# Attention output products issued per half of the output tokens: 64 stationary columns each, on partitions 0-63 and 64-127 of one bank

## The chip, the cores and the metric

The kernel runs on one core of one Trainium2 chip. The metric is the device time of one execution in microseconds (us); three runs of the kernel before gave 456.74, 456.89 and 459.79, median 456.89.

## What is computed

Three layers follow one another: a gated linear attention, an MLP that mixes tokens and then channels, and a mixture of eight experts in which a token keeps the expert of its predecessor unless its gate says otherwise. The change touches the first.

```python
# q, k, v, alpha: (2, 8, 768, 48)
for t in range(S):
    state = alpha[:, :, t, :, None] * state + einsum('bhd,bhe->bhde', k[:, :, t], v[:, :, t])
    y[:, :, t] = einsum('bhd,bhde->bhe', q[:, :, t], state)
x = y as (B, S, 384)
u = x + token_mix(x);  x = u + relu(u @ w_ch1) @ w_ch2
out = p[e] * (relu(x @ w1[e]) @ w2[e])      # e chosen for each token
```

## The kernel before

The attention works on 12 chunks of 128 tokens (`NU`), six for each of the two batch entries, with all 8 heads in a chunk as 4 pairs of heads (`NP`). A head's 48 columns are padded to 64, so that a pair fills 128 partitions. A chunk n has three steps on PE, in an order that `schedule()` writes out once for all engines:

- A: transposes of alpha, k and q (L1279). From them ACT and DVE make the running products of alpha (`later`, L1011, and `upto`, L1017, two scans on DVE), and with these the scaled `kn` and `qn`.
- B: transposes of `kn` (L1291) and the scores, `kn` times `qn` (L1299). The two heads of a pair lie on partitions 0-63 and 64-127 of both operands and go to banks 3 and 4; each product uses 64 rows of the array. DVE masks the scores into `ms` (L1036), one tile for each head of the pair.
- C: `kt` times v (L1315), from which DVE makes the new `state` (L1049) and POOL the `faded` state of the next chunk (L776); then the output products, which the change touches. For each pair of heads these are one product with `qn` stationary and 96 columns of `faded` moving (L1326), and for each head of the pair one with `ms` stationary and 48 columns of v moving (L1330). They add up in one bank, 128 tokens on the 128 partitions. The last one raises `y_ok`.

`y_ok` lets ACT copy the bank into `xt_hi` (L857); DVE then writes the rest, `xt_lo` (L1078). On ACT's queue the copies of token weights, `wt_hi` (L861), stand behind `xt_hi` in the first chunks; POOL makes `wt_lo` from them (L744), and on POOL's queue `faded` of the next chunk can stand behind a `wt_lo`. SP's loads of v for chunk n+3 wait for `y_ok` of chunk n too.

The first six chunks run alone, one after another, with A of chunk n+2, B of chunk n+1 and C of chunk n in one round. The last six are spread among the products of the channel MLP of the first batch entry (L1216 to L1218, three for each fp32 product, of two rounded halves), on the same PE queue. After them come the second batch entry's MLP and the experts, which need all chunks.

A matrix product of plain fp32 stands in the trace as two records on PE and two weight loads on PEld: a chunk's L1326 are 4 products and 8 records, its L1330 are 8 products and 16 records. The tiles named `vb`, `kt`, `qn`, `ms` are double or triple buffers. `HW` is 64, `DH` 48, `W2` 96.

## Time and profile before

| | |
|---|---|
| time of the profiled execution | 458.34 us |
| its span, first to last instruction | 456.5 us |
| median of the three timed runs | 456.89 us |
| PE busy | 436.4 us (96%), 2986 records |
| PE weight loads busy | 420.4 us (92%) |
| DVE / ACT / POOL busy | 271.0 (59%) / 164.2 (36%) / 78.6 us (17%) |
| granted clock of TensorE, mean | 0.992 |
| L1330, 192 records | 27.4 us busy |
| L1326, 96 records | 20.1 us busy |

PE's records overlap: a record's duration holds its way through the array, and the next one starts long before it ends. What a group of products costs is therefore read from the starts of records, not from their durations. PEld's records, the weight loads, overlap in the same way.

### The profile page before, as it was taken

To read this page: it belongs to the slowest core of one execution; us is meant where nothing else is said; L and a number is where in the kernel's file an instruction comes from. 1 tells how busy PE (TensorE), PEld (TensorE's weight loads), DVE (VectorE), ACT (ScalarE), POOL (GpSimd) and SP (SyncE) were. 2 spreads that over 40 slices of the span, in tenths; PEclk is the share of its full clock that TensorE was granted. 3 is DMA by queue.
4 is the path that set the end of the run, shared out by engine and by line. 5 is a ranking of instruction groups with operands and counts; after the bars stand their busy time and mean duration, and the time that the engine had idled before them with its cause. 6 is when DMAs were issued, how large, how long until landed. Compare 5 with 4: busy or idle time off the path is not lost.

```text
span 456.5 us, 7587 instructions
## 1 busy us (share of the span) xinstructions
PE 436.4 (96%) x2986; PEld 420.4 (92%) x2986; DVE 271.0 (59%) x533; ACT 164.2 (36%) x323; POOL 78.6 (17%) x119
## 2 busy tenths in 40 slices
PE   4999899999999999999999999999999999999992
PEld 3998899999999989999999999988889999999992
DVE  6878743647557363255487676653379676586420
ACT  2223143222314121154335454132377365474310
POOL 3024230020203000203122200023112211212101
PEclk9999999999999999999999999899999999999998
DMA  9999933303442301961040210013979367460001
GB/s 147 210 230 280 227 51 121 54 19 114 61 125 32 105 1 42 394 224 52 1 153 11 97 36 1 1 52 114 338 279 331 129 250 279 113 245 27 17 16 37
DMA packets 75915, 57.26 MB, mean 125 GB/s; under 512 B 52170, under 2 KB 71414, under 8 KB 75872
## 3 DMA queue, kind: packets, MB, share of 16 engines
q1 hardware_dynamic: 74080, 51.96, 41.0%
q0 software_dynamic: 1792, 4.73, 2.8%
q8 instruction: 26, 0.43, 0.4%
q14 instruction: 17, 0.14, 0.1%
HBM read 48.79 MB, written 8.68 MB: 126 GB/s over the span
## 4 chain that ended last, share of the span: by engine, by line
PE 88%; DVE 5%; issue 1%; DMA 1%; ACT 1%; POOL 1%; SPq 1%; DVEq 0%; POOLq 0%
PE bank L1216 23%; PE bank L1217 22%; PE bank L1218 22%; PE bank L1330 4%; PE bank L1279 3%; PE bank L1299 3%; PE bank L1326 2%; PE bank L1315 2%; PE bank L1417 2%; PE bank L1374 1%; PE bank L1235 1%; DMA qb<-in_q 1%; PE bank L1291 1%; PE bank L1252 1%; DVE upto L1017 1%
## 5 line engine op out<-in xcount | busy, mean ns | idle before, releaser
L980 DVE TENSOR_TENSOR expert_lo<-raw_expert,expert_hi 128x512 fp32r<-128x512 f32 x96 | 64.6, 705 | 0.0
L900 ACT CAST expert_hi<-raw_expert 128x512 fp32r<-128x512 f32 x96 | 54.6, 621 | 2.8 <-DMA raw_expert<-in_moe_w 2.8
L1091 DVE SCALAR_TENSOR_TENSOR hc_lo<-bank,hc_hi 128x384 fp32r<-128x384 f32 x48 | 26.6, 554 | 46.1 <-ACT hc_hi L885 46.0
L885 ACT ACTIVATE hc_hi<-bank 128x384 fp32r<-128x384 f32 x48 | 23.5, 491 | 83.6 <-PE bank L1218 82.9
L1216 PE MATMUL bank<-ut_hi,wc_hi 128*128 128x384 f32 x144 | 50.1, 348 | 1.0 <-DVE vt L1100 1.0
L1216 PE MATMUL bank<-hc_hi,wc_hi 128*128 128x384 f32 x144 | 49.2, 342 | 0.0
L1218 PE MATMUL bank<-ut_hi,wc_lo 128*128 128x384 f32 x144 | 48.6, 338 | 0.0
L1217 PE MATMUL bank<-ut_lo,wc_hi 128*128 128x384 f32 x144 | 48.6, 338 | 0.0
L1217 PE MATMUL bank<-hc_lo,wc_hi 128*128 128x384 f32 x144 | 48.3, 335 | 0.0
L1218 PE MATMUL bank<-hc_hi,wc_lo 128*128 128x384 f32 x144 | 48.3, 335 | 0.0
L1216 PE MATMUL bank<-expert_hi,hT_hi 128*128 128x384 f32 x128 | 44.7, 349 | 0.1
L1217 PE MATMUL bank<-expert_lo,hT_hi 128*128 128x384 f32 x128 | 43.3, 339 | 0.0
L1218 PE MATMUL bank<-expert_hi,hT_lo 128*128 128x384 f32 x128 | 43.3, 338 | 0.0
L1100 DVE TENSOR_TENSOR vt<-bank,vt 128x384 f32<-128x384 f32 x48 | 26.0, 553 | 25.1 <-PE bank L1218 24.9
L1216 PE MATMUL bank<-xT_hi,expert_hi 128*128 128x256 f32 x144 | 40.4, 280 | 0.0
L1218 PE MATMUL bank<-xT_hi,expert_lo 128*128 128x256 f32 x144 | 40.4, 280 | 0.0
L1217 PE MATMUL bank<-xT_lo,expert_hi 128*128 128x256 f32 x144 | 40.3, 280 | 0.0
L757 POOL DMA_INDIRECT out_y<-y_out,dest x16 | 17.4, 1085 | 90.2 <-DVE y_out L1000 90.1
L910 ACT ACTIVATE hT_hi<-bank 128x512 fp32r<-128x512 f32 x24 | 14.4, 599 | 46.5 <-PE bank L1218 46.5
L1216 PEld LDWEIGHTS bank<-ut_hi,wc_hi 128*128 128x128 f32 x144 | 27.5, 191 | 1.9 <-DVE vt L1100 1.4
L1000 DVE TENSOR_SCALAR y_out<-bank,gate 128x384 f32<-128x384 f32 x16 | 9.9, 618 | 30.4 <-PE bank L1218 30.4
L1217 PEld LDWEIGHTS bank<-ut_lo,wc_hi 128*128 128x128 f32 x144 | 27.5, 191 | 0.0
(192 smaller groups left out, 979.8 us busy)
## 6 DMA issues: line engine op xcount, KB each, us to landing
raw_expert<-in_moe_w SPq DMA_DIRECT2D x16, 1536.0 KB, 10.8
route_sb<-in_moe_w_ch SPq DMA_DIRECT2D x10, 576.0 KB, 5.2
raw_late<-in_moe_w_ch SPq DMA_DIRECT2D x6, 576.0 KB, 4.6
xg<-sorted_rows SPq DMA_DIRECT2D x14, 193.0 KB, 4.0
ab<-in_alpha SPq DMA_DIRECT2D x12, 192.0 KB, 5.4
kb<-in_k SPq DMA_DIRECT2D x12, 192.0 KB, 5.0
qb<-in_q SPq DMA_DIRECT2D x12, 192.0 KB, 5.0
vb<-in_v SPq DMA_DIRECT2D x12, 192.0 KB, 4.7
```

Source lines behind the costliest of these rows:

```text
L757: g.indirect_dma_start(out_rows, bass.IndirectOffsetOnAxis(ap=dest[:, u % 4:u % 4 + 1].bitcast(U32), axis=0), y_out[u % 2], None, bounds_c ...
L885: a.activation(hc[0][:, s[3], :], src[:, 0:TW], ACT.Relu).then_inc(mix_hi, 1)
L900: a.copy(hi, whole).then_inc(e_hi, 1)
L910: a.activation(hT[0][:, pair * 512:(pair + 1) * 512], pair_bank(pair)[:, :], ACT.Relu).then_inc(hhi_ok, 1)
L980: ins = d.tensor_tensor(lo, whole, hi.bitcast(F32), ALU.subtract)
L1091: ins = d.scalar_tensor_tensor(lo, src, 0.0, hi.bitcast(F32), ALU.max, ALU.subtract)
L1100: d.tensor_tensor(tt, group_bank(g)[:, 0:TW], tt, ALU.add).then_inc(mix_dve, 1)
L1216: mm(dst, left[0], right[0], start=start, stop=False)
L1217: mm(dst, left[0], right[1], start=False, stop=False)
L1218: return mm(dst, left[1], right[0], start=False, stop=stop)
L1279: last = tr(bank[bk][:, p * P:(p + 1) * P], src[n % 2][:, p * P:(p + 1) * P], ident[:])
L1330: last = mm(yb[:, h * DH:(h + 1) * DH], ms[n % 2][j][:, p * P:(p + 1) * P], vv[:, h * DH:(h + 1) * DH], start=False, stop=j == 1)
```

## The change

Each output product is issued twice, once for tokens 0-63 and once for tokens 64-127 of the chunk: the stationary operand is cut to 64 of its 128 columns, the output goes to partitions 0-63 or 64-127 of the same bank, and the moving operand is the same in both. In the built program the two halves carry a tile of 128 rows and 64 columns, at column 0 and at column 64. Waits, buffers and the other engines' programs are as before. A chunk's output products go from 12 to 24.

```diff
                     for p in range(NP):
-                        mm(yb[:, p * W2:(p + 1) * W2], qn[n % 3][:, p * P:(p + 1) * P],
-                           faded[:, p * W2:(p + 1) * W2], start=True, stop=False)
+                        for half in range(2):
+                            rows, at = slice(half * HW, (half + 1) * HW), p * P + half * HW
+                            mm(yb[rows, p * W2:(p + 1) * W2], qn[n % 3][:, at:at + HW],
+                               faded[:, p * W2:(p + 1) * W2], start=True, stop=False)
                         for j in range(2):
                             h = 2 * p + j
-                            last = mm(yb[:, h * DH:(h + 1) * DH], ms[n % 2][j][:, p * P:(p + 1) * P],
-                                      vv[:, h * DH:(h + 1) * DH], start=False, stop=j == 1)
+                            for half in range(2):
+                                rows, at = slice(half * HW, (half + 1) * HW), p * P + half * HW
+                                last = mm(yb[rows, h * DH:(h + 1) * DH], ms[n % 2][j][:, at:at + HW],
+                                          vv[:, h * DH:(h + 1) * DH], start=False, stop=j == 1)
                     last.then_inc(y_ok, 1)
```

On PE, in the first chunk, the program before has these rows from the last product ahead of the output products on (an output's partitions x columns; x4 is four alike; one pair of heads and the start of the next):

```order
L1315 MATMUL bank<-vb_55,kt_83 128x96 x4
L1326 MATMUL bank<-faded,qn_65 128x96
L1330 MATMUL bank<-vb_55,ms_68 128x48
L1330 MATMUL bank<-vb_55,ms_69 128x48
L1326 MATMUL bank<-faded,qn_65 128x96
```

and the changed one these:

```order
L1315 MATMUL bank<-vb_55,kt_83 128x96 x4
L1328 MATMUL bank<-faded,qn_65 64x96 x2
L1334 MATMUL bank<-vb_55,ms_68 64x48 x2
L1334 MATMUL bank<-vb_55,ms_69 64x48 x2
L1328 MATMUL bank<-faded,qn_65 64x96 x2
```

Each output product has become two neighbours of half the partitions and the same columns; nothing else stands between them. On PE in the ninth chunk, among the channel MLP, the end of the output products and what follows was

```order
L1326 MATMUL bank<-faded,qn_67 128x96
L1330 MATMUL bank<-vb_57,ms_68 128x48
L1330 MATMUL bank<-vb_57,ms_69 128x48
L1216 MATMUL bank<-hc_hi,wc_1_hi 128x384
L1217 MATMUL bank<-hc_lo,wc_1_hi 128x384
```

and is now

```order
L1328 MATMUL bank<-faded,qn_67 64x96 x2
L1334 MATMUL bank<-vb_57,ms_68 64x48 x2
L1334 MATMUL bank<-vb_57,ms_69 64x48 x2
L1216 MATMUL bank<-hc_hi,wc_1_hi 128x384
L1217 MATMUL bank<-hc_lo,wc_1_hi 128x384
```

so the products of the MLP follow the output products directly, as before, and no step has changed its place on any engine.

## Rows read from the trace of the kernel before

**Rows 1.** The page: PE's busy time, and engines' shares of the chain that ended last.

```profile
PE 436.4 (96%) x2986; PEld 420.4 (92%) x2986; DVE 271.0 (59%) x533; ACT 164.2 (36%) x323; POOL 78.6 (17%) x119
PE 88%; DVE 5%; issue 1%; DMA 1%; ACT 1%; POOL 1%; SPq 1%; DVEq 0%; POOLq 0%
```

**Rows 2.** Windows, six late chunks: length, then busy PE, PEld, DVE, ACT, POOL, clock.

```profile
74.00:176.00 102.00, 100.96 (x719) 98.58 (x718) 57.95 (x104) 25.68 (x50) 12.22 (x8) 1.00 0.27 59
```

**Rows 3.** Timeline of PE, second chunk: start us, length us, line, out<-in, stationary rows*columns, records.

```profile
23.14 0.60 PE L1291 MATMUL bank<-ident,kn 128*128 128x128 f32 x4
23.67 1.16 PE L1299 MATMUL bank<-qn,kn 64*128 64x128 f32 x16
24.76 1.13 PE L1315 MATMUL bank<-vb,kt 128*128 128x96 f32 x8
25.73 0.39 PE L1326 MATMUL bank<-faded,qn 128*128 128x96 f32 x2
25.95 0.57 PE L1330 MATMUL bank<-vb,ms 128*128 128x48 f32 x4
...
28.37 0.40 PE L1279 MATMUL bank<-ident,ab 128*128 128x128 f32 x2
```

**Rows 4.** Timeline of PE, ninth chunk: first output product, first product behind them.

```profile
114.92 0.39 PE L1326 MATMUL bank<-faded,qn 128*128 128x96 f32 x2
...
117.54 0.42 PE L1216 MATMUL bank<-hc_hi,wc_hi 128*128 128x384 f32 x1
```

**Rows 5.** Lines L1330, L1426: weight loads, duration ns min/median/max; 128 columns, then 8.

```profile
L1330 PEld LDWEIGHTS bank<-vb,ms x192: 191/192/193, 19.3 to 176.4; 128*128 128x128 f32 x192
L1426 PEld LDWEIGHTS bank<-ident,route_sb x12: 83/86/88, 202.6 to 303.3; 128*8 128x8 f32 x12
```

**Rows 6.** Timeline of the weight loads, second chunk: L1330's first.

```profile
25.87 0.19 PEld L1330 LDWEIGHTS bank<-vb,ms 128*128 128x128 f32 x1
```

**Rows 7.** Timeline of PE around products of 8 stationary columns, a column tile of 32.

```profile
202.56 0.34 PE L1218 MATMUL bank<-wt_hi,gt_lo 128*128 128x384 f32 x1
202.74 0.49 PE L1426 MATMUL bank<-ident,route_sb 128*8 128x128 f32 x3
203.06 0.49 PE L1434 MATMUL bank<-ident,route_sb 128*8 128x128 f32 x3
203.31 0.31 PE L1374 MATMUL bank<-identr,xt_hi 128*128 128x128 f32 x1
203.45 0.27 PE L1374 MATMUL bank<-identr,xt_lo 128*128 128x128 f32 x1
```

**Rows 8.** Timeline of PE, the smallest products of the kernel.

```profile
334.52 0.35 PE L1450 MATMUL bank<-route_sb 8*17 8x1 f32 x8
334.73 0.24 PE L1453 MATMUL bank<-ident,route_sb 8*1 8x8 f32 x4
```

**Rows 9.** Timeline of PE cut at 23.87 us: score records started by then.

```profile
23.67 0.38 PE L1299 MATMUL bank<-qn,kn 64*128 64x128 f32 x2
```

**Rows 10.** Timeline of DVE: starts of four scans; in brackets idle before, and releaser.

```profile
23.28 1.23 DVE L1011 TENSOR_TENSOR_SCAN later<-aflat,ones_z 128x516 f32<-128x516 f32 x1 [0.21 <-POOL faded L776]
...
31.81 1.23 DVE L1011 TENSOR_TENSOR_SCAN later<-aflat,ones_z 128x516 f32<-128x516 f32 x1 [2.17 <-POOL faded L776]
...
39.60 1.23 DVE L1011 TENSOR_TENSOR_SCAN later<-aflat,ones_z 128x516 f32<-128x516 f32 x1 [1.47 <-POOL faded L776]
...
46.35 1.23 DVE L1011 TENSOR_TENSOR_SCAN later<-aflat,ones_z 128x516 f32<-128x516 f32 x1 [0.43 <-POOL faded L776]
```

**Rows 11.** Timeline of PE, end of the first six chunks.

```profile
51.59 1.16 PE L1299 MATMUL bank<-qn,kn 64*128 64x128 f32 x16 [1.22 <-DVE ms L1036]
52.68 1.13 PE L1315 MATMUL bank<-vb,kt 128*128 128x96 f32 x8
```

**Rows 12.** Line L578 in 41 to 42 us: load of v for chunk 6.

```profile
L578 SPq DMA_DIRECT2D vb<-in_v x1: 1416/1416/1416, 41.2 to 41.2; - x1
...
DMA to landing us min/median/max: 10.1/10.1/10.1
```

## Prediction, made before the run

> **What bounds the kernel now.** The page comes first: PE is busy for 96% of the span and holds 88% of the chain that ended last [rows 1], so time that PE saves can be time saved. Then the windows: while the last six chunks run among the MLP, PE is idle for 1.04 us of 102, at full clock [rows 2]. The first six chunks are looked at apart, because there DVE, POOL and the loads keep pace with PE.
>
> Next, the timeline of PE gives what the change works on. The output products of a chunk take from 25.73 to 28.37 us, 2.64 us for 24 records [rows 3], and 2.62 us among the MLP [rows 4]: **110 ns for a record**. The two records of L1326, 96 columns moving, take 0.22 us from start to start, and four times that leave 1.76 us for L1330's 16 records, 0.11 each with half the columns [rows 3]. So the moving columns don't set the pace. The weight load does: 128 columns for every record. A load of 128 columns lasts 192 ns, one of 8 columns 86 ns [rows 5], which is 0.88 ns a column over a fixed latency; 128 columns make 113 ns, which is the pace.
>
> **What the change adds and removes.** For each chunk 24 records with loads of 128 columns become 48 with loads of 64. By 0.88 ns a column a load then holds its path for 56 ns. Streaming is priced from L1426 and L1434, whose loads are tiny: three records with 128 columns moving take 0.32 us [rows 7], 107 ns or 0.84 ns a column; that makes 81 ns for 96 columns and 40 ns for 48. Issuing is no limit: eight small products start within 0.21 us, 26 ns each [rows 8], so a pair of halves needs 52 ns.
>
> What decides is whether the two halves of a product run side by side. No row shows two column halves at work. The nearest is the scores, the two heads of a pair on two row halves of the array: two records start within the first 0.2 us [rows 9], and 16 take 1.09 us, 68 ns each, for loads of the same 128 columns [rows 3], where full-array records take 110. They differ in one point: the row halves read different partitions, the column halves read all 128 partitions twice over. That is the main doubt.
>
> Bounds for a chunk, then:
> - side by side: a pair costs the larger of its load, streaming and issue, 81 ns for L1326 and 56 ns for L1334; 8 x 81 + 16 x 56 = 1.54 us, **1.10 us less** than 2.64;
> - one after the other: each record costs the larger of 81 or 56, so 16 x 81 + 32 x 56 = 3.09 us, 0.45 more.
>
> Break-even is 2.64 / 24 = 110 ns for a pair. I take the first end: it is what the row halves do.
>
> **Changing the tile.** Each chunk now goes from 128-column work to 64-column work and back. Two rows bound this. Around the row-tiled scores, four transposes at 109 ns would end at 23.58 and L1299 starts at 23.67; its eight pairs at 111 ns would end at 24.56 and L1315 starts at 24.76; L1315's eight at 111 would end at 25.65 and L1326 starts at 25.73 [rows 3]. That is 0.09 + 0.20 + 0.08 = 0.37 us a visit. Around the column-tiled products of 8 columns, the first starts 0.18 us after the product before it, which is the pace of 384 columns, and afterwards the next two start at 203.31 and 203.45, no later than two records at 109 ns from the last one, near 203.28 [rows 7]: nothing. The change makes column tiles, so I take 0 and keep 0.37 as the bound.
> The Trainium skill (TensorEngine Tiling (Array Packing), Key Properties) says that a change of tiling mode drains the engine. The trace agrees for the row tile and shows no such stall at the column tile; by the rule each visit would cost something like the 0.37 us.
>
> **Where the time goes after that.** *Last six chunks.* PE is the limit there [rows 2], and behind the output products come MLP products that don't read them [rows 4]. The whole saving counts: 6 x 1.10 = **6.6 us**. ACT's copy of the bank still has the whole MLP ahead of it as cover; DVE has 44 us of idle time in the 102.
>
> *First six chunks.* They follow a loop over DVE: its scan for a chunk waits for POOL's `faded`. The tightest spacing of scans is 46.35 - 39.60 = 6.75 us; the two before are 7.79 and 8.53, with 1.47 and 2.17 us of waiting for `faded` [rows 10]. There `faded` stands behind `wt_lo` on POOL, that waits for `wt_hi` on ACT, and that stands behind `xt_hi`, which waits for the end of the output products. If these end two and three times 1.10 us earlier, both spacings can shrink to 6.75: 1.78 + 1.04 = 2.8 us by the scan at 39.60. From there to 51.59, where PE waits 1.22 us for DVE's `ms` [rows 11], the loop holds no output product, so those of the fourth and fifth chunk give nothing. Next in line is a load: v of the sixth chunk is issued at 41.2 and takes 10.1 us [rows 12], so L1315 at 52.68 [rows 11] can't start before 51.3. Of the 2.8 us at most 1.4 arrive; the sixth chunk's own products then give 1.10. Sum **2.5 us**, with 1.1 (the loop doesn't move) and 3.9 (the load is earlier too) as bounds.
>
> Everything behind, the MLP and experts with their weight loads, is ordered by PE and moves along. Sum: 6.6 + 2.5 = 9.1 us off the profiled execution's 458.34, so 449.2. Its time is 1.45 above the median of the runs shown; on the median the forecast is 456.89 - 9.1 = **447.8 us**. All times below are on the median.
>
> **The rivals.**
> *Drained tiles.* The halves run side by side, but each visit pays the row tile's 0.37 us: 0.73 saved in a chunk, 6 x 0.73 + 1.4 + 0.73 = 6.5 off, 450.4. For it: the rows around the scores. Against: the rows around the 8 columns.
>
> *One path is shared.* If the loads of the two halves take turns, a pair costs 112 ns and a chunk 24 x 112 = 2.69 us; if only the streams take turns, 8 x 162 + 16 x 81 = 2.59. Either way the time stays, 456.9, and up to 461 with drains. For it: both halves need the same partitions. A third way to the same figure is that loads stop overlapping products: 8 x (81 + 56) + 16 x (56 + 40) = 2.63 us. Against that last one: before, a load over all rows begins at 25.87 [rows 6] while L1326's two records, from 25.73 on for 0.39 us [rows 3], are still in the array.
> The Trainium skill (TensorE: Matmul & The Clock Gate, Part 3, The mechanism) says that a weight load overlaps running products only when its row group differs. Both halves use all row groups, so by that rule this third way would hold and the gain would be nil; the trace disagrees with the rule already before the change.
>
> *Slower: the halves run one after the other.* Place: L1328 and L1334. Price: 3.09 us a chunk, 0.45 more; 12 x 0.45 = 5.4 us, 462.3, and with drains 0.82 x 12 = 9.8, 466.7. It decides as soon as a pair takes over 110 ns. For it: no row of two column tiles at once, and twice the records. Against: the score pairs.
>
> **How the numbers follow.** Side by side without drains 0.56, with drains 0.10, one path shared 0.15, one after the other 0.19. About 1% (4.6 us) is what a measurement of this kernel tells from no change. The first two are faster by more than that, the third within it, the last beyond: faster 0.66, same 0.15, slower 0.19. The likeliest case's own range is 446.3 (6.6 + 3.9 off) to 450.5 (little of the first six chunks, or drains). To leave out no more than 0.2, the whole range takes in the shared path with some drain: 446 to 460.
>
> **What would show it.** Right: 288 more records on PE; L1328 and L1334 in pairs that start within 20 ns, the pairs 55 to 85 ns apart; the products of a chunk in 1.5 to 1.6 us; loads of 64 columns near 135 ns long; PE waiting longer for DVE or a v load near 50 us; the first product behind the ninth chunk's no later than its usual pace. Pairs near 110 ns mean a shared path; records evenly 56 to 81 ns apart mean turns; a gap of 0.1 to 0.2 us at either edge means drains. The forecast would be wrong altogether if the granted clock fell below 1.00 where PE now waits for DVE.

## The result, and the profile after

The changed kernel is about 1% faster: its median is 454.3 us, and the ratio of its runs to those of the kernel before beside it is 0.9904, 95% interval 0.9879 to 0.9930. On the median of the three runs shown, 456.89 us, that is 452.5 us, 4.4 us less where 9.1 were forecast. The sign was right and the size a little under half; the medians of this comparison, 456.9 and 454.3, are only 2.6 us apart. (Runs in which the chip was disturbed are left out of every ratio and of the medians of these comparisons.) The profiled execution took 454.57 us with a span of 452.8, beside 458.34 and 456.5 of before: 3.8 us less.

The page of the changed kernel, busy time and shares of the chain that ended last:

```profile
PE 429.6 (95%) x3274; PEld 411.5 (91%) x3274; DVE 271.3 (60%) x533; ACT 164.6 (36%) x323; POOL 80.5 (18%) x119
PE 84%; DVE 5%; DMA 3%; SPq 2%; issue 2%; ACT 1%; POOL 1%; DVEq 0%; POOLq 0%
```

PE has the 288 records more that were expected, and 6.8 us less of busy time [rows 1]. New in the chain are DMA with 3% and SP's queue with 2%; both had 1%.

The timeline of PE in the second chunk, the rows that answer to [rows 3]:

```profile
23.84 1.13 PE L1315 MATMUL bank<-vb,kt 128*128 128x96 f32 x8
24.91 0.39 PE L1328 MATMUL bank<-faded,qn 128*64 128x96 f32 x4
25.12 0.39 PE L1334 MATMUL bank<-vb,ms 128*64 128x48 f32 x8
25.34 0.35 PE L1328 MATMUL bank<-faded,qn 128*64 128x96 f32 x4
...
25.74 0.35 PE L1328 MATMUL bank<-faded,qn 128*64 128x96 f32 x4
...
26.32 0.39 PE L1334 MATMUL bank<-vb,ms 128*64 128x48 f32 x8
26.64 0.66 PE L1279 MATMUL bank<-ident,ab 128*128 128x128 f32 x4
```

Twelve records for a pair of heads now start within 0.40 us (25.34 to 25.74), where six took 0.66. L1334's eight take 0.22 us, four pairs 54 ns apart on average; record by record the two of a pair start 7 ns apart, and in the steady run the pairs 58. The chunk takes 26.64 - 24.91 = 1.73 us instead of 2.64. Of the 1.73, four pairs of heads are 1.59, and the last group, 26.32 to 26.64, takes 0.32 instead of 0.22: 0.10 is the way out. On the way in, eight records at 111 ns from 23.84 would end at 24.73, and the first output product starts at 24.91: 0.18 late, where before L1326 came 0.08 late [rows 3]. The second pair of the first L1328 is late too: that group takes 0.21 us, the later ones 0.18. The second record behind the chunk starts 0.16 us after the first (26.64 to 26.80 in the same view cut finer), where it was 0.13 before. The edges that are new come to 0.10 + 0.03 + 0.10 + 0.03, about 0.25 us a visit.

The loads of L1334, to be set against [rows 5]: 138 ns instead of 192, as the fixed latency and 0.88 ns a column had it, and the last one starts 6.0 us earlier than before (170.4, 176.4).

```profile
L1334 PEld LDWEIGHTS bank<-vb,ms x384: 137/138/138, 19.3 to 170.4; 128*64 128x64 f32 x192
```

*The first six chunks.* The scans on DVE follow the forecast. The two that answer to the last two of [rows 10]:

```profile
37.01 1.23 DVE L1011 TENSOR_TENSOR_SCAN later<-aflat,ones_z 128x516 f32<-128x516 f32 x1 [0.68 <-POOL faded L776]
43.77 1.23 DVE L1011 TENSOR_TENSOR_SCAN later<-aflat,ones_z 128x516 f32<-128x516 f32 x1 [0.43 <-POOL faded L776]
```

The first of these two stands 2.6 us ahead of its place in [rows 10], 39.60, where the forecast had 2.8, and the next follows at 6.76 us, the tightest spacing of before. Then PE runs into loads. Its timeline from the seventh chunk's transposes of k on:

```profile
42.79 1.09 PE L1279 MATMUL bank<-ident,kb 128*128 128x128 f32 x4 [2.53 <-DMA qb<-in_q]
...
52.23 1.13 PE L1315 MATMUL bank<-vb,kt 128*128 128x96 f32 x8 [0.86 <-DMA vb<-in_v]
...
55.02 0.44 PE L1216 MATMUL bank<-xt_hi,wt_hi 128*128 128x384 f32 x1
```

PE waits 2.53 us for k (k and q share a semaphore), then needs 1.09 us for four transposes that take 0.60 at full clock [rows 3], and later waits 0.86 us for v. Before, there was no wait for a load here at all. The first product of the MLP was at

```profile
56.28 0.42 PE L1216 MATMUL bank<-xt_hi,wt_hi 128*128 128x384 f32 x1
```

so the first six chunks gave 1.26 us, not 2.5. From here to the last record of `ms` times v it is 120.15 us before and 115.41 now: the late six gave 4.74.

*The clock.* Windows of the changed kernel (length, then busy PE, PEld, DVE, ACT, POOL, clock, DMA share, GB/s):

```profile
42.60:46.00 3.40, 3.21 (x16) 2.91 (x18) 2.87 (x5) 0.38 (x1) 0.84 (x1) 0.50 1.06 363
74.00:176.00 102.00, 100.93 (x889) 97.72 (x889) 59.51 (x106) 26.28 (x52) 12.23 (x8) 1.00 0.28 61
192.80:196.20 3.40, 3.40 (x15) 3.40 (x14) 1.10 (x4) 0.86 (x2) 0.00 (x0) 0.50 0.65 226
213.30:216.70 3.40, 3.40 (x13) 3.40 (x13) 1.27 (x8) 1.09 (x4) 0.95 (x1) 0.50 0.02 5
```

and of the kernel before, its only one ahead of the last few us:

```profile
285.40:288.80 3.40, 3.40 (x15) 3.40 (x15) 1.81 (x10) 0.59 (x2) 0.00 (x0) 0.50 0.00 0
```

The late chunks run at full clock as before [rows 2]. But the changed kernel ran three stretches of 3.4 us at half the clock (1.2 GHz for 2.4), the kernel before one. Each costs half its length, 1.7 us at most. In both kernels the clock falls once more at the end, where PE has no work left.

### The profile page after: what moved, and what is told of

It reads as the page before. It is cut to its first block, busy times and chain, and to the rows that moved or that the text cites. A ratio compares the mean times of both kernels' runs of the same rounds, so it can differ in the third digit from the quotient of the medians.

```text
span 452.8 us, 8163 instructions
## 1 busy us (share of the span) xinstructions
PE 429.6 (95%) x3274; PEld 411.5 (91%) x3274; DVE 271.3 (60%) x533; ACT 164.6 (36%) x323; POOL 80.5 (18%) x119
## 4 chain that ended last, share of the span: by engine, by line
PE 84%; DVE 5%; DMA 3%; SPq 2%; issue 2%; ACT 1%; POOL 1%; DVEq 0%; POOLq 0%
PE bank L1216 23%; PE bank L1217 22%; PE bank L1218 22%; DMA vb<-in_v 2%; PE bank L1279 2%; PE bank L1421 2%; PE bank L1299 2%; SPq L574 2%; PE bank L1378 1%; PE bank L1315 1%; PE bank L1334 1%; PE bank L1328 1%; PE bank L1235 1%; DMA qb<-in_q 1%; PE bank L1252 1%
## 5 line engine op out<-in xcount | busy, mean ns | idle before, releaser
L1216 PEld LDWEIGHTS bank<-hc_hi,wc_hi 128*128 128x128 f32 x144 | 27.6, 192 | 0.3
```

The lines of the kernel that those rows point to most:

```text
L1216: mm(dst, left[0], right[0], start=start, stop=False)
```

## The experiments

The time of each kernel that was timed in rounds. "Ratio" is to the kernel before on the same chip; "clock" is the granted clock, median over the runs.

| kernel | median us | ratio, 95% interval | clock | span profiled |
|---|---|---|---|---|
| changed, first time | 454.3 | 0.990 (0.988 to 0.993) | 0.984 | 452.8 |
| a_again, changed once more | 454.2 | 0.992 (0.986 to 0.998) | 0.985 | 452.2 |
| after_ref, changed, a third time | 454.4 | 0.985 (0.979 to 0.991) | 0.985 | 453.7 |
| after_pads | 453.3 | 0.988 (0.981 to 0.995) | 0.984 | 451.3 |
| before_pads | 457.9 | 0.997 (0.992 to 1.002) | 0.991 | 460.7 |
| after_loads | 449.1 | 0.984 (0.978 to 0.990) | 0.994 | 446.2 |
| after_loads_2, the same once more | 453.7 | 0.988 (0.983 to 0.993) | 0.984 | 451.2 |
| before_loads | 457.9 | 1.002 (0.997 to 1.006) | 0.992 | 455.2 |
| kt_halves | 453.9 | 0.988 (0.977 to 1.000) | 0.981 | 451.5 |
| after_wide | 453.5 | 0.982 (0.976 to 0.988) | 0.988 | 451.9 |
| best_loads | 445.8 | 0.971 (0.965 to 0.977) | 0.990 | 444.1 |
| best_wide | 445.9 | 0.968 (0.962 to 0.974) | 0.990 | 443.7 |

The kernel before, beside a_again, had 457.4 us at a clock of 0.993; beside best_loads it had 459.6 at 0.989 and beside after_ref 460.4 at 0.989. A ratio there holds that too, so ratios of different chips can't be set against each other closely.

### Does the wait near 42 us recur? (a_again)

The changed kernel, unedited.

> The changed kernel once more, nothing edited, as the standard for the runs beside it. The first profile has three stretches of half clock, 3.41 us each: at 42.6 us, behind a wait of PE for the load of k (2.5 us), and at 192.8 and 213.3, behind the final transposes of the attention MLP. Theory: each such stretch costs about 1.6 us, the first belongs to the change (PE is early and waits for a load), and the later two fall by chance, as the one at 285 us did in the kernel before. Then this run has the wait and a stretch near 42 us again, while those after 190 us may stand elsewhere or be missing. Rival: column tiles themselves lower the clock; then stretches of half clock lie within or right behind output products, in late chunks too. Ratio to the kernel before 0.988 to 0.993 by both.

In its profile the clock is one half from 42.3 and from 192.5 us, 3.4 us each, and there is no stretch near 213. PE waits 2.5 us for the same k and 1.8 for v. So the wait recurs. The third profile of this kernel (after_ref, below) has it too:

```profile
41.72 0.63 PE L1279 MATMUL bank<-ident,kb 128*128 128x128 f32 x4 [2.25 <-DMA qb<-in_q]
```

but there the transposes behind it run at full clock, and the fall comes at 50.9 us, beside a wait of 2.27 us for v, and lasts 6.8. The waits belong to the changed kernel; where and whether the clock falls behind them varies from one execution to the next. The first product of the MLP was at 55.66 us in a_again and 56.69 in after_ref, so the 1.26 us of the first profile is the best of three.

### What does a change of tile cost? (mixed, half0, plain8)

**mixed** undoes the change for the products with `qn`, so that each pair of heads goes to the narrow tile and back.

```diff
-                        for half in range(2):
-                            rows, at = slice(half * HW, (half + 1) * HW), p * P + half * HW
-                            mm(yb[rows, p * W2:(p + 1) * W2], qn[n % 3][:, at:at + HW],
-                               faded[:, p * W2:(p + 1) * W2], start=True, stop=False)
+                        mm(yb[:, p * W2:(p + 1) * W2], qn[n % 3][:, p * P:(p + 1) * P],
+                           faded[:, p * W2:(p + 1) * W2], start=True, stop=False)
```

> Only the products of ms and v are cut into halves; those of qn and faded are issued whole again, so that the tile changes eight times in a chunk instead of twice. Theory (each change of tile costs about 0.15 us, 0.29 for the way in and out): a chunk's output products take 8 x 111 ns for the whole records, 16 x 56 for the halves and 8 x 0.15 for the changes, 0.89 + 0.90 + 1.2 = 3.0 us from the first to the next step, against 1.73 with all cut. Rival (the edges seen in the changed kernel are the start of a new stream, not the tile): 1.8 to 2.0 us.

Timeline of PE, second chunk:

```profile
26.20 0.39 PE L1326 MATMUL bank<-faded,qn 128*128 128x96 f32 x2
...
26.89 0.46 PE L1326 MATMUL bank<-faded,qn 128*128 128x96 f32 x2
27.28 0.44 PE L1332 MATMUL bank<-vb,ms 128*64 128x48 f32 x8
27.65 0.46 PE L1326 MATMUL bank<-faded,qn 128*128 128x96 f32 x2
...
29.17 0.66 PE L1279 MATMUL bank<-ident,ab 128*128 128x128 f32 x4
```

A chunk takes 2.97 us, more than the 2.64 of before, although L1332's pairs are as near to each other as in the changed kernel. Two records of L1326 take 0.39 us instead of 0.22, eight of L1332 0.37 instead of 0.22. A pair of heads takes 27.65 - 26.89 = 0.76 us, so a round trip to the narrow tile and back costs 0.76 - 0.22 - 0.22 = 0.32. The single execution took 461.95 us. The change of tile is not free.

**half0** leaves out the second half of the tokens in all chunks but the first: 12 narrow products instead of 24 in a chunk.

```diff
-                        for half in range(2):
+                        for half in range(1 if n else 2):
...
-                            for half in range(2):
+                            for half in range(1 if n else 2):
```

> From the second chunk on only the first halves are issued, all at column 0; the second half of the tokens is left out, so the output isn't the reference's. Theory A (any tile of 64 columns pays at its edges): the first output record starts about 0.20 us after the last of kt, and the next step 0.15 us after the last record, as in the changed kernel. Theory B (only the second column position pays): 0.11 and 0.05. In between, 8 records at 81 ns and 16 at 56 ns, 1.5 us, the same as two halves side by side, if a single tile isn't slower than two.

Timeline of PE, second chunk:

```profile
24.46 0.38 PE L1328 MATMUL bank<-faded,qn 128*64 128x96 f32 x2
...
24.89 0.34 PE L1328 MATMUL bank<-faded,qn 128*64 128x96 f32 x2
...
25.29 0.34 PE L1328 MATMUL bank<-faded,qn 128*64 128x96 f32 x2
...
26.18 0.66 PE L1279 MATMUL bank<-ident,ab 128*128 128x128 f32 x4
```

A pair of heads takes 0.40 us and the chunk 1.72 for half of the work: as much as the changed kernel takes for all of it. The second half of the columns costs nothing, and the edges don't depend on a second tile being at work. The single time, 456.18 us, has three half-clock stretches in it and waits of 1.3 to 2.8 us for loads, and was not lower for the work left out.

**plain8** asks why [rows 7] had shown no such cost. There the products of 8 columns are transposes; here they are issued as plain products with the same operands, two records each.

```diff
-                        last = tr(bank[1][0:E, r * P:(r + 1) * P], stay[:, r, :], ident[:])
+                        last = mm(bank[1][0:E, r * P:(r + 1) * P], stay[:, r, :], ident[:], start=True, stop=True)
...
-                        last = tr(bank[2][0:E, r * P:(r + 1) * P], oh[:, r, :], ident[:])
+                        last = mm(bank[2][0:E, r * P:(r + 1) * P], oh[:, r, :], ident[:], start=True, stop=True)
```

> The changed kernel, but the transposes of 8 stationary columns (two lines, in the mixture of experts, three products each at each of four visits) are issued as plain fp32 products with the same operands, two records each, instead of as transposes. It asks why the rows around them showed no cost for the change of tile, the reason for which the prediction took 0. Theory A (a transpose does not pay what a plain product pays at a narrower tile): now the first of them starts 0.1 us or more later than the pace of the product before it, and the next full-width product 0.15 us later than its own pace, 0.25 to 0.35 us a visit over 4 to 8 visits beside 12 more records. Rival B (tiles of 32 columns at the edge are free in either form): the gaps stay at the pace of the neighbours, and only the added records count, under 0.1 us a visit. The whole time moves by less than 3 us either way, so the gaps decide, not the time.

Timeline of PE, the place of [rows 7]:

```profile
203.34 0.34 PE L1218 MATMUL bank<-wt_hi,gt_lo 128*128 128x384 f32 x1
203.61 0.82 PE L1430 MATMUL bank<-ident,route_sb 128*8 128x128 f32 x6
204.27 0.82 PE L1438 MATMUL bank<-ident,route_sb 128*8 128x128 f32 x6
205.02 0.33 PE L1378 MATMUL bank<-identr,xt_hi 128*128 128x128 f32 x1
205.18 0.27 PE L1378 MATMUL bank<-identr,xt_lo 128*128 128x128 f32 x1
```

Now the first starts 0.27 us after the product before it, where 0.18 was the pace; twelve at 110 ns end at 204.93 and the next starts at 205.02, with 0.16 to the one behind it instead of 0.11. That is 0.09 + 0.09 + 0.05 = 0.23 us, at each of the four places to within 0.02. As plain products the 8-column tiles pay; as transposes, with the same shape and the same mark of a narrow tile, they did not. The single time, 461.35 us, holds a wait of 5.1 us for a load of v and says nothing on this.

### Must the halves be neighbours? (blocks)

The same 24 products, all of tokens 0-63 ahead of all of tokens 64-127.

```diff
-                    for p in range(NP):
-                        for half in range(2):
+                    for half in range(2):
+                        for p in range(NP):
...
-                        for j in range(2):
-                            h = 2 * p + j
-                            for half in range(2):
-                                rows, at = slice(half * HW, (half + 1) * HW), p * P + half * HW
+                            for j in range(2):
+                                h = 2 * p + j
...
```

> The changed kernel, but a chunk's output products are written as all 12 products of tokens 0-63 first and then all 12 of tokens 64-127, instead of the two halves of each product as neighbours. Work, tiles, loads and sums are the same. Theory A (the gain comes from two neighbours on different column halves that overlap; each half by itself keeps the pace that one half alone showed, 0.398 us a pair of heads): a chunk's output products take 0.205 to the first, 8 x 0.398 and 0.152 behind the last, about 3.3 us against 1.73; the six late chunks lose 1.6 us each, 9 to 10 us in all, so 463 to 467 us. Rival B (the gain comes from the shorter loads alone, and what stands next to what does not matter): 1.73 us a chunk, no change from the changed kernel, 452 to 457. Rival C (PE's queue runs ahead far enough to mix the blocks): between, 1.8 to 2.5 us a chunk.

Timeline of PE, second chunk, around the change from one half to the other:

```profile
26.10 0.38 PE L1328 MATMUL bank<-faded,qn 128*64 128x96 f32 x2
...
27.51 0.21 PE L1332 MATMUL bank<-vb,ms 128*64 128x48 f32 x1
27.52 0.30 PE L1328 MATMUL bank<-faded,qn 128*64 128x96 f32 x1
27.56 0.28 PE L1332 MATMUL bank<-vb,ms 128*64 128x48 f32 x2
...
29.24 0.66 PE L1279 MATMUL bank<-ident,ab 128*128 128x128 f32 x4
```

3.14 us for a chunk, 0.50 more than before the change, and 463.05 us in the one execution. Only around 27.5 us, where the last products of one half stand next to the first of the other, do the two lines run into each other. So it is the neighbour on the other half that brings the gain, not the shorter load, and the order in the program decides it.

### Where do the waits for k and v come from? (after_pads, before_pads, after_loads, before_loads, after_loads_2)

SP issues all loads in one queue. Its timeline in the changed kernel (DMA-issuing instructions, start and length):

```profile
36.09 0.73 SPq L574 DMA_DIRECT2D kb<-in_k  x1
...
38.96 3.08 SPq L629 DMA_DIRECT2D sorted_rows<-yrow  x1
42.09 1.41 SPq L578 DMA_DIRECT2D vb<-in_v  x1
```

The load of v stands behind two writes of padding for the experts (L627, L629, 3.1 MB together). after_pads and before_pads put these three rounds later, in the changed kernel and in the kernel before.

```diff
-                    if n == 4:
+                    if n == 7:
```

> The changed kernel with the two 3.1 MB writes of padding rows issued seven chunks in instead of four, so that they no longer stand ahead of the loads of k, q and v for the sixth and seventh chunk. Theory (the first six chunks were held by loads): PE no longer waits 2.5 us for k at 40 us and 0.9 us for v at 51, the half clock near 42 us goes, and the first MLP product, at 55.0 us in the changed kernel, comes at 52.5 to 53.5; the whole is 1.5 to 2.5 us faster than the changed kernel. Rival (DVE's loop holds that stretch, loads or not): the MLP starts at 54.5 or later, gain under 0.5 us.

> The kernel before with the same padding writes moved, and nothing of the change. Theory: the loads held only the faster PE, so here the first MLP product stays at 56.0 to 56.3 us and the time within 0.5 us of the kernel before. If the writes held both kernels alike, it is 1.5 us or more faster and the first six chunks' shortfall isn't the change's.

The wait for v was gone, but the time did not move as expected: the first product of the MLP was at 55.34 us, not between 52.5 and 53.5. PE's waits and the clock in after_pads:

```profile
PE bank L1279 <- DMA qb<-in_q: 3.2, 2, 2.2
```

```profile
41.10:47.90 6.80, 5.57 (x32) 5.04 (x33) 6.00 (x11) 0.58 (x1) 0.84 (x1) 0.50 1.24 187
```

k is as late as in the unedited kernel, and the half clock behind its wait lasts twice as long. So v was not alone in holding the sixth chunk back. In before_pads the edit brought nothing (0.997).

The k for which PE waits is issued at 36.09 us, no earlier than before (35.60, by the same view). In SP's program it stands behind the loads of the MLP's first weights and the gate (`load_block(0)` and what follows it, in round 3). after_loads and before_loads move those two rounds later as well.

```diff
-                    if n == 3:
+                    if n == 5:
```

> The changed kernel with the padding writes at chunk eight and, beyond that, the loads of the first MLP weight block and of the gates (1.2 MB) issued after the inputs of the eighth chunk instead of the sixth: inputs of chunks 7 and 8 stand ahead of them. The profile with the padding writes alone still waits 2.2 us for k at 40 us and then runs 6.8 us at half clock. Theory: PE is early, the wait for a load costs twice, by itself and by the half clock behind it. Then here the wait for k is under 0.5 us, no half clock lies between 38 and 50 us, and the first MLP product comes at 51.5 to 53.5 us against 55.0 and 55.3. Rival (the half clock comes from the column tiles): it stays near 42 us though nothing waits.

> The kernel before with the same two moves of loads and no column halves. Theory: DVE's loop holds these chunks there, so the first MLP product stays at 55.5 to 56.9 us and the time within 0.5 us of the kernel before. Against the run beside it this gives what the column halves are worth when no load is in the way: 12 x 0.78 less about 2 us that the loop swallows, 6.5 to 8 us by the theory, about 4 us by the rival.

The same load of k in after_loads, PE's longest waits of 15 to 57 us there, and the first product of the MLP in after_loads and in before_loads:

```profile
32.28 0.83 SPq L574 DMA_DIRECT2D kb<-in_k  x1
```

```profile
PE bank L1299 <- DVE ms L1036: 1.4, 2, 1.2
PE bank L1279 <- DMA qb<-in_q: 1.3, 1, 1.3
```

```profile
51.94 0.45 PE L1216 MATMUL bank<-xt_hi,wt_hi 128*128 128x384 f32 x1
```

```profile
56.20 0.42 PE L1216 MATMUL bank<-xt_hi,wt_hi 128*128 128x384 f32 x1
```

The load is issued 3.8 us earlier and PE doesn't wait for it; the 1.3 us are for an earlier chunk's. The first product of the MLP is 56.20 - 51.94 = 4.26 us earlier than in before_loads, and the longest wait but that one is for DVE's `ms`, as in [rows 11]. Not all of that is the halves': the first output product already starts 0.89 us earlier, before any of them has run. First rows of k's transposes and of the output products in after_loads, then in before_loads:

```profile
10.12 0.63 PE L1279 MATMUL bank<-ident,kb 128*128 128x128 f32 x4 [0.81 <-DMA qb<-in_q]
18.20 0.39 PE L1328 MATMUL bank<-faded,qn 128*64 128x96 f32 x4
```

```profile
10.31 1.09 PE L1279 MATMUL bank<-ident,kb 128*128 128x128 f32 x4 [0.81 <-DMA qb<-in_q]
19.09 0.39 PE L1326 MATMUL bank<-faded,qn 128*128 128x96 f32 x2
```

PE was at its full pace 5 us sooner in that execution (four transposes in 0.63 us at 10 us, where before_loads needs 1.09, and 0.75 still at 15). That leaves about 3.4 us for the halves, if the head start lasts to the end of the six chunks: the 2.6 of the scans and 0.8 of the sixth chunk's own products. Both profiles are at full clock from there to their last few us, and their spans differ by 455.2 - 446.2 = 9.0 us, of which the halves make 9.0 - 0.9 = **8.1 us**: 3.4 and 4.7. The moves alone bring nothing (1.002). So the loads held back what the change saved.

> The changed kernel with both moves of the loads on SP (the block loads of the MLP weights two rounds later, the padding three rounds later), once more and beside the next kernel on one chip. If the gain of 9 us holds: 447 to 452 us, ratio 0.980 to 0.988; no wait of PE over 1.5 us for k or v of a later chunk, and a granted clock of 1.00 over 40 to 60 us. If it was chance: 453 to 456 and a half-clock stretch near 42 us.

On another chip the typical run was 453.7 us, in the range that was named for chance. Its profile has a wait of 1.45 us for k already at 32.7 us (the one that was 1.3 in after_loads, with full clock behind it), and half clock from 34.0, from 191.0 and from 279.8 us, 3.4 us each. Three such stretches, at 1.7 us, are 5.1 us, and the two spans are 451.2 - 446.2 = 5.0 apart. So moving the two groups removes the wait of 2.5 us but not all waits for k, and the 8.1 us are what the halves are worth at full clock, not what a typical run gives.

### The late stretches (after_ref, after_wide)

In the profiles of the changed kernel, a_again, after_ref, after_loads_2, kt_halves and half0 the clock fell to one half at 191 to 195 us, and in before_pads and plain8 at 197 to 198; in the kernel before, before_loads, after_pads, after_loads, mixed and blocks it did not. The place in the program is the same: PE waits 0.52 us for DVE's `gt_lo` and then, behind three transposes, runs the router's logits, 18 records with 9 columns moving. after_wide moves the 9 columns ten times over; the records stay 112 ns apart, the pace of the load of 128 columns.

```diff
+WIDE = 90
...
-                            last = mm(bank[0][:, r * (E + 1):(r + 1) * (E + 1)], vtile(ch, r, i), wgl[:, i, :],
+                            last = mm(bank[0][:, r * WIDE:(r + 1) * WIDE], vtile(ch, r, i),
+                                      wgl[:, i, :].unsqueeze(1).broadcast_to([P, WIDE // (E + 1), E + 1]),
```

> The changed kernel as it is, beside the next two on one chip. As before: 452 to 455 us, a half-clock stretch of 3.4 us near 42 us and one near 192, granted clock 0.984 to 0.986 in the typical run.

> The changed kernel, but the router's logits (a line of 36 products, 72 records, at four places) move 90 columns instead of 9: the 9 columns of the gate weights ten times over, and the same 9 of the result are used. The pace stays that of the 128-column weight load, 111 ns a record (90 columns at 0.84 ns are 76 ns), so the edit costs nothing by itself. In the changed kernel PE waits 0.52 us at 188.7, then runs these 18 records, and 1.3 us behind them the granted clock falls to one half at 192.8. Theory A (the fall follows the wait and the light products): the stretch near 192 is gone, the typical run has one stretch less, clock 0.990 to 0.993, 1.6 us faster than the unedited kernel beside it. Rival B (the fall has nothing to do with how many columns the logits move): the stretch is there as before, at 192 us, and the times agree within 0.5 us.

A window of 4 us behind the logits, in after_ref (logits at 191.69 us) and then in after_wide (at 192.08):

```profile
194.00:198.00 4.00, 4.00 (x19) 4.00 (x19) 1.71 (x10) 1.08 (x3) 0.00 (x0) 0.57 0.76 267
```

```profile
194.00:198.00 4.00, 4.00 (x32) 4.00 (x30) 1.91 (x10) 1.33 (x4) 0.00 (x0) 1.00 0.85 297
```

The late stretch is gone, the median clock goes from 0.985 to 0.988, and the time from 454.4 to 453.5, half of the 1.6 us expected, with intervals that overlap; a stretch of 6.8 us from 50.0 us on, behind waits for DVE's `ms` and for v, stands in this profile too. after_ref had its early stretch at 50.9 us and not near 42, as was expected. That the 9 columns have to do with the late fall is not shown: of the 15 profiles with 9 columns (best_loads below among them) six have no fall there either, so its absence from the two with 90 can be chance. Why the changed kernel's typical clock is lower (0.985 beside 0.993), with the same rows ahead of the late fall, is not settled.

### More products in halves (kt_halves, best_loads, best_wide)

kt times v is written in halves too; its two halves move different columns of v.

```diff
-                        last = mm(ub[:, p * W2:(p + 1) * W2], kt[n % 2][:, p * P:(p + 1) * P],
-                                  vv[:, p * W2:(p + 1) * W2], start=True, stop=True)
+                        for half in range(2):
+                            rows, at = slice(half * HW, (half + 1) * HW), p * P + half * HW
+                            cols = slice(p * W2 + half * DH, p * W2 + (half + 1) * DH)
+                            last = mm(ub[rows, cols], kt[n % 2][:, at:at + HW], vv[:, cols], start=True, stop=True)
```

> The changed kernel with the products of kt and v cut into column halves too; since only each head's own block of the state is read, each half takes 48 columns of v instead of 96 (the blocks that nothing reads are left out). Theory: pairs side by side at about 56 ns, 8 pairs for 8 full records at 111: 0.89 becomes 0.45 us for a chunk, and no further change of tile, since the output products follow. In the last six chunks 6 x 0.44 = 2.6 us, in the first six under 0.5 (loads): 2.5 to 3.2 us faster than the changed kernel. Rival (a product of column halves saves only where the moving columns are shared by both halves): no gain, since here the two halves stream different columns.

```profile
22.99 0.67 PE L1318 MATMUL bank<-vb,kt 128*64 128x48 f32 x16
23.49 0.35 PE L1330 MATMUL bank<-faded,qn 128*64 128x96 f32 x4
```

0.50 us from the first to the output products, instead of 1.07 (23.84 to 24.91 above): pairs 58 ns apart where the records were 111, and the change of tile has moved ahead of them. So halves that move different columns run side by side too, and the rival falls. The time hardly moves, where 2.5 to 3.2 us were expected: the clock is 0.981, with half-clock stretches from 41.9, 52.2 (twice as long) and 192.1 us, and PE waits 3.0 us for v.

best_loads puts this and the moves of the loads together, and writes the router's logits in halves:

```diff
-                            last = mm(bank[0][:, r * (E + 1):(r + 1) * (E + 1)], vtile(ch, r, i), wgl[:, i, :],
-                                      start=i == 0, stop=i == KD - 1)
+                            for half in range(2):
+                                rows = slice(half * HW, (half + 1) * HW)
+                                last = mm(bank[0][rows, r * (E + 1):(r + 1) * (E + 1)], vtile(ch, r, i)[:, rows],
+                                          wgl[:, i, :], start=i == 0, stop=i == KD - 1)
```

> The kernel with the loads moved, and the same cut into column halves for two more groups: kt times v (4 products of 96 columns a chunk, each row half of the bank with its 48 columns of v) and the router's logits (36 products of 9 columns). By pairs of halves at 58 ns in place of records at 111: the kt products 0.50 us a chunk in place of 0.9 to 1.0, and no second tile change, since the output products follow at the same tile: 6 late chunks x 0.45 = 2.7 us, and 0 to 1.5 in the first six. Logits: 72 records at 111 ns become 72 pairs at 58, 3.8 us, less 4 visits x 0.3 = 2.6 us. Sum 5 to 7 us off the kernel with the loads moved: 442 to 446 us. Rival (the logits' edges and the waits of DVE behind them take it back, and DVE sets the first six chunks): 2.7 us only, 447 to 449. Rival (a faster PE waits for k or v again and its clock falls): no gain, 449 to 453.

445.8 us, 7.9 less than after_loads_2 beside it, where 5 to 7 were expected; some 2.7 us of that go with the clock, 0.990 beside 0.984. It is 2.9% faster than the kernel before on that chip. Its timeline at the logits:

```profile
184.56 1.22 PE L1425 MATMUL bank<-wgl,vt 128*64 128x9 f32 x36
```

To the next product it is 1.15 us, instead of 1.94 in after_ref, at this place and two others; at the fourth PE then waits 0.9 us for ACT. From the first product of the MLP to the last of `ms` and v it is 113.1 us, 115.4 in after_loads: `kt` in halves is worth 2.3 us in the late six, of 2.7 expected. PE no longer waits for a load between 15 and 57 us, only for DVE.

best_wide adds the 90 columns to these halves.

> The fastest kernel so far (loads moved, kt and logits in column halves) with the logits' halves moving 90 columns instead of 9. Here the halves' pace rises from 58 ns a pair to at least 76 by the moving columns, 36 pairs at four places: 72 x 0.018 = 1.3 us more. Theory A: the stretch near 187 us is gone, 1.6 us back: 444.0 to 446.0, even with the kernel without the edit (445.8). Rival B: the stretch stays, and it is 1.3 us slower: 446.5 to 447.5.

445.9 us. The 18 pairs of a place slow from 58 to 78 ns each, as expected, and the stretch that best_loads had at 186.7 us is gone in the profile of best_wide, which has one at 34 us, behind a wait of 1.7 us for k, in its place. The times agree; the edit pays nothing here.

## Why the prediction was right and wrong

Three terms of the sum failed: the change of tile, taken as 0, costs about 0.25 us a visit; the first six chunks gave 1.26 us and not 2.5, because of a load that the prediction had not looked at; and the clock behind the chunks was not in the sum at all. What the halves save while they run was right.

**Side by side: right.** The loads of [rows 5] gave the latency and the slope that make 138 ns for 64 columns, and the scores gave the reason to take the first bound. A pair of L1334 takes 58 ns in its steady run, 54 on average, and was forecast at 56; two pairs of L1328 and four of L1334 take 0.40 us, forecast 2 x 81 + 4 x 56 = 0.39. half0 shows that a half beside another costs nothing, and blocks that this hangs on the order. The rivals "one path is shared" and "one after the other" fall. The reading of the rule on weight loads was too narrow. The Trainium skill (TensorE: Matmul & The Clock Gate, Part 3, The mechanism) has the sentence that the prediction goes by, but says just above it that a load is also pulled ahead where it goes to the background weight buffer, so it did not speak against the change; the trace, with the load of [rows 6] inside a running product, agrees that loads over the full array overlap; which buffer they go to no run shows.

**"I take 0" for the change of tile: wrong.** The last loads start 6.0 us earlier than before, of which the first six chunks had given 1.26; the late six gave the other 4.7, 0.79 each and not 1.10, 6.6 in all. Of the 0.31 that each lacks, 0.25 are the edges; the rest is the steady pace, 1.59 us for the four pairs of heads where 1.54 was forecast. The 0 came from [rows 7], and plain8 shows why these rows misled: transposes of 8 columns don't pay, plain products of the same shape do. The rival "drained tiles", at 0.10, was the true case, with 0.25 us where it had 0.37, and its time, 450.4, was nearer. The Trainium skill (TensorEngine Tiling (Array Packing), Key Properties) says that a change of tiling mode drains the engine; the traces agree, with 0.25 us a visit here and 0.32 us a round trip in mixed. The same section of the Trainium skill says that different tiles load and multiply in parallel; the 7 ns between two halves that share all 128 rows agree with that.

**The first six chunks: the loop right, the load wrong.** The scans moved as said, 2.6 us of 2.8. "Next in line is a load: v of the sixth chunk" named one load and overlooked the one ahead of it in the same queue. The k of the seventh chunk is issued no earlier than before, and PE, now early, waits 2.5 us for it. Then the clock fell, as the last sentence of the prediction had feared for another wait, DVE's: it was one half for 3.4 us behind this wait, and v was late besides. 1.26 us of 2.5 were left. With the loads out of the way the same step is worth about 3.4 us: the mechanism of the upper bound, 3.9, with 2.6 for 2.8 and 0.8 for 1.1.

**The clock behind the chunks: not in the sum.** On the profiled executions, the forecast was 449.2 and the result 454.57, 5.4 us apart. Of these 1.9 are the late six chunks (1.5 of it the change of tile), 1.2 the first six, and about 1.7 the clock behind the chunks: two stretches against one, 1.7 us each. The last 0.7 us are not the change's: from PE's last record to the end it is 8.5 us before and 9.2 after, and over the other kernels' profiles anything from 8.6 to 9.5. The medians show the same of the clock: the changed kernel's mean clock stands for (1 - 0.985) x 454.2 = 6.8 us, that of the kernel before for (1 - 0.993) x 457.4 = 3.2, some 2 us of each in the profiles at the end, where PE has no work. At the same clock they would be 3.6 us further apart, 6.8, where 3.2 were measured in that comparison.

That after_loads and before_loads differ by 9.0 us, next to the 9.1 of the forecast, is luck: 4.7 stands for 6.6, 3.4 for 2.5, and 0.9 is a head start.

**The range** of 446 to 460 held the time; the likeliest case's own, 446.3 (446.4 by its terms) to 450.5, did not, and "faster by over 1%" had 0.66 where the ratio lies at 1.0%.

## What to carry to other kernels

The fp32 products here, with 9 to 96 moving columns, ran at the pace of the load of their 128 stationary columns, 0.11 us a record. Written as two column halves that are neighbours in the program they ran at up to nearly twice that pace (58 ns a pair with 48 columns), and each visit to the narrow tile cost about 0.25 us, so put such products next to each other and leave short visits alone. Before counting a gain at the start of a kernel, go through the load queue in its order and write down for every load, not only the next one, when it lands and when its reader will now want it. A wait of PE that is new can cost more than its length: look at the granted clock behind it. And before crediting a change with a difference of two profiles, compare the rows ahead of it: 0.89 us of one here was there before the first changed product.

## What the runs showed of the hardware that was not expected

- A 64-column half of a product costs nothing beside its neighbour on the other half, though both read all 128 partitions: 1.72 us for a chunk with one half, 1.73 with both.
- Of two products of the same shape and tile, the plain one pays for the change of tile (0.23 us a visit in plain8) and the transpose does not.
- Behind a wait of 2.5 us for a load PE ran at half its clock for 3.4 us, and in after_pads, behind one of 2.2 us, for 6.8; in after_ref it ran on at full clock behind a wait of 2.25 us for the same load. Late in the kernel such stretches came behind a wait of 0.52 us and 18 records of 9 columns, in 9 of 15 profiles; none came there in the two with 90 columns.
